# Bonus term of a linear-attention kernel written onto the diagonal of the packed scores instead of added as its own product

### What is the reference?

```python
# r, k, v, w: (4, 8, 768, 48); u: (8, 48)
for t in range(S):
    cur = einsum('bhd,bhe->bhde', u * k[t], v[t])
    y[t] = einsum('bhd,bhde->bhe', r[t], state + cur)
    state = w[t] * state + einsum('bhd,bhe->bhde', k[t], v[t])
x = y.reshape(3072, 384)
h = ((x @ w1) * (x @ w2)) @ w3 @ w_out
out = relu6-gate(h @ w_in) @ w_out2     # g = h * min(max(h + 3, 0), 6) / 6
```

### What does the change do?

The three `cv` products on GpSimd, the `cv` tile, its semaphore and the transposes go. In slot 7 a third predicated copy with a mask of the diagonal puts `coef` into `AS`, ahead of the product of that slot and of the second predicated copy, with waits on `coef` and, behind the product, on the new copy. Set-up makes one more mask.

```diff
-    cv = room("cv", [P, GB, DM], FP32, ruk_at)
-    mtmp = room("mtmp", [P, 2, 2, HALF], FP32, cursor[0])
+    mtmp = room("mtmp", [P, 3, 2, HALF], FP32, cursor[0])
-    mask = room("mask", [P, 2, HALF], U8)
+    mask = room("mask", [P, 3, HALF], U8)
...
             e.wait_ge(pe_S, n)
-            e.wait_ge(pool_cv, n)
...
     def pe_y(pe, g, bb, dst):
-        for kk in range(KD):
-            nc.tensor.matmul(dst[:, kk * T:(kk + 1) * T], cv[:, bb, kk * P:(kk + 1) * P], ident[:], is_transpose=True,
-                             start=(kk == 0), stop=False, skip_group_check=True)
         for p in range(PAIRS):
             nc.tensor.matmul(dst[p % 2 * HALF:(p % 2 + 1) * HALF, p // 2 * T:(p // 2 + 1) * T], state[:, b, p, 0:2 * HD],
-                             X[:, 0, bb * PAIRS + p, :], start=False, stop=False, skip_group_check=True)
+                             X[:, 0, bb * PAIRS + p, :], start=(p < 2), stop=False, skip_group_check=True)
...
-            pe.wait_ge(pool_cv, n + 1)
             pe.wait_ge(act_E, 2 * (n + 1))
...
             e.wait_ge(pool_ruk, n + 1)
-            if n:
-                e.wait_ge(pool_cv, n)
             nc.vector.tensor_reduce(coef[:]...)
...
         elif slot == 7:
             e.wait_ge(act_R, 2 * n + 2)
             e.wait_ge(dve_R, 2 * n + 2)
+            e.wait_ge(dve_coef, n + 1)
+            ln.inc(nc.vector.copy_predicated(
+                AS[:].rearrange("s (o q) t -> s o q t", o=2),
+                mask[:, 2, :].unsqueeze(1).unsqueeze(1).to_broadcast([P, 2, Q, HALF]),
+                spread(coef[:].rearrange("t b (p o) -> t o (b p)", o=2), HALF)))
             update(32).then_inc(dve_X64, 1)
+            ln.wait()
             take(1)
...
-        elif slot == 6:
-            e.wait_ge(dve_coef, n + 1)
-            e.wait_ge(v_in, 48 * (n + 1))
-            lp.inc(nc.gpsimd.tensor_tensor(cv[:, :, 0:H * HD]..., nv[:, 0], spread(coef[:], HD), ALU.mult))
-            for o in range(2):
-                ins = nc.gpsimd.tensor_tensor(cv[:, :, H * HD:]..., nv[:, 1, ...], spread(coef[:, :, o::2], TD), ALU.mult)
...
+                (same, [[HALF, 2], [1, HALF]], -1, ALU.is_ge),
+                (same, [[-HALF, 2], [-1, HALF]], 1, ALU.is_ge)):
```

More of the change, by code:

```diff
@@ L247, in program @@
     pool_link = sem("pool_link")
-    pool_ruk, pool_cv, pool_lo, pool_w12, pool_dec = (
-        sem("pool_" + x) for x in ("ruk", "cv", "lo", "w12", "dec"))
+    pool_ruk, pool_lo, pool_w12, pool_dec = (
+        sem("pool_" + x) for x in ("ruk", "lo", "w12", "dec"))
     HEAD = ((0, D), (HALF, HALF + D))
@@ L635, in pool_round @@
                                     ALU.mult).then_inc(pool_ruk, 1)
-        elif slot == 6:
-            e.wait_ge(dve_coef, n + 1)
-            e.wait_ge(v_in, 48 * (n + 1))
-            lp.inc(nc.gpsimd.tensor_tensor(cv[:, :, 0:H * HD].rearrange("t b (h d) -> t b h d", h=H), nv[:, 0],
-                                           spread(coef[:], HD), ALU.mult))
-            for o in range(2):
[L642 to L647, removed]
         elif slot == 8:
@@ L1156, in _ @@
                                 pattern=[[-1, P]], channel_multiplier=1).then_inc(setup_pool, 1)
-        inside, before = mtmp[:, 0], mtmp[:, 1]
+        inside, before, same = mtmp[:, 0], mtmp[:, 1], mtmp[:, 2]
         lp.inc(nc.gpsimd.memset(mtmp[:], 1.0))
@@ L1163, in _ @@
                 (before, [[HALF, 2], [8, 8], [0, 8]], -1, ALU.is_gt),
-                (before, [[-HALF, 2], [0, HALF]], 1, ALU.is_ge)):
+                (before, [[-HALF, 2], [0, HALF]], 1, ALU.is_ge),
+                (same, [[HALF, 2], [1, HALF]], -1, ALU.is_ge),
+                (same, [[-HALF, 2], [-1, HALF]], 1, ALU.is_ge)):
             lp.wait()
```

### Where does the old version spend its time?

One profiled execution on the slowest core, in us unless ns is written; L12 is line 12 of the kernel. 1 busy time (PEld: TensorE's weight loads), 2 busy tenths in 40 slices (PEclk: granted clock), 3 DMA queues, 4 the chain that ended last, 5 costly groups with the idle time before them and its releaser, 6 DMA issues.

```text
span 953.2 us, 17693 instructions
## 1 busy us (share of the span) xinstructions
PE 916.0 (96%) x7480; PEld 792.7 (83%) x7480; DVE 560.0 (59%) x713; ACT 365.5 (38%) x588; POOL 196.4 (21%) x148
## 2 busy tenths in 40 slices
PE   3887999999999999999999999999999999999998
PEld 2777878878888787887888889999999999999997
DVE  7898879696696876968744553343343333333333
ACT  4556333433434433344334453333333333332323
POOL 4676343332423234223220000000000000000000
PEclk9998999999999999999999999999999999999999
DMA  9950303214133031330113110000000000000000
GB/s 225 230 112 1 67 2 68 47 23 67 16 54 67 2 68 15 54 67 2 18 40 128 45 55 1 22 13 1 34 1 1 34 1 1 33 0 0 33 0 33
DMA packets 133623, 40.03 MB, mean 42 GB/s; under 512 B 125184, under 2 KB 131328, under 8 KB 133168
## 3 DMA queue, kind: packets, MB, share of 16 engines
q1 hardware_dynamic: 132624, 35.66, 17.4%
q10 hardware_dynamic: 864, 3.15, 1.0%
q0 software_dynamic: 64, 0.20, 0.1%
HBM read 34.28 MB, written 4.72 MB: 41 GB/s over the span
## 4 chain that ended last, share of the span: by engine, by line
PE 87%; DVE 8%; ACT 2%; issue 2%; DMA 1%; DVEq 0%; ACTq 0%
PE bank L888 21%; PE bank L670 18%; PE HB L908 11%; PE bank L682 10%; PE bank L908 5%; PE PT L908 5%; DVE X L501 3%; PE HB L325 3%; PE HB L315 2%; PE bank L751 1%; PE HB L409 1%; PE HB L397 1%; PE PT L315 1%; DVE XR L566 1%; PE HB L355 1%
## 5 line engine op out<-in xcount | busy, mean ns | idle before, releaser
L1104 DVE SCALAR_TENSOR_TENSOR graw<-gt,bank 128x512 f32<-128x512 f32 x95 | 65.3, 688 | 179.9 <-ACT gt L997 179.9
L997 ACT ACTIVATE gt<-bank 128x512 f32<-128x512 f32 x95 | 56.7, 597 | 188.4 <-PE bank L888 188.4
L501 DVE TENSOR_TENSOR X<-X,T 128x1024 f32<-128x1024 f32 x72 | 109.6, 1522 | 19.6 <-PE HB L334 18.8
L670 PE MATMUL bank<-xh,w12l 128*128 128x512 f32 x288 | 114.2, 397 | 0.0
L670 PE MATMUL bank<-xl,w12h 128*128 128x512 f32 x288 | 114.0, 396 | 0.0
L888 PE MATMUL bank<-zh,wil 128*128 128x512 f32 x288 | 114.0, 396 | 0.0
L888 PE MATMUL bank<-zl,wih 128*128 128x512 f32 x288 | 113.7, 395 | 0.0
L670 PE MATMUL bank<-xh,w12h 128*128 128x512 f32 x288 | 113.1, 393 | 0.0
L888 PE MATMUL bank<-zh,wih 128*128 128x512 f32 x288 | 111.9, 389 | 0.0
L1106 DVE TENSOR_TENSOR gl<-graw,gh 128x512 fp32r<-128x512 f32 x95 | 65.8, 692 | 66.3 <-ACT gh L1001 66.3
L709 POOL TENSOR_TENSOR abl<-ab,abh 128x512 fp32r<-128x512 f32 x40 | 54.0, 1350 | 186.7 <-ACT abh L705 186.7
(11 more groups left out here) (148 smaller groups left out, 1847.3 us busy)
## 6 DMA issues: line engine op xcount, KB each, us to landing
nw<-in_w SPq DMA_DIRECT2D x12, 384.0 KB, 4.7
nr<-in_r SPq DMA_DIRECT2D x12, 384.0 KB, 3.4
nk<-in_k SPq DMA_DIRECT2D x12, 384.0 KB, 4.8
out_y<-osb SPq DMA_DIRECT2D x24, 192.0 KB, 1.9
nv<-in_v SPq DMA_DIRECT2D x12, 256.0 KB, 3.7
w3n<-in_moe_w ACTq DMA_DIRECT2D x6, 512.0 KB, 4.7
wiraw<-in_moe_w_in SPq DMA_DIRECT2D x1, 3072.0 KB, 11.3
woraw<-in_moe_w_out SPq DMA_DIRECT2D x3, 768.0 KB, 6.1
```

Of the source, the lines that this page charges most:

```text
L501: return nc.vector.tensor_tensor(inner(X, size), inner(X, size), products(size), ALU.mult)
L670: last = nc.tensor.matmul((pa if kind == "a" else pb)[:, :], lhs, (xh, xl, xh)[part][par][:, kk, :], start=(i == 0), stop=(i == UP // 2 - 1))
L997: nc.scalar.activation(gt[:], hb[f % 2][:, :], ACT.Relu, bias=3.0).then_inc(act_t, 1)
L1104: nc.vector.scalar_tensor_tensor(graw[:], gt[:], 6.0, hb[f % 2][:, :], ALU.min, ALU.mult).then_inc(dve_g, 1)
```

### How fast was the old version?

| | |
|---|---|
| time, median of 3 runs | 957.19 us (955.45 to 957.67) |
| profiled execution: its time, its span | 954.92 us, 953.2 us |
| TensorE (PE) busy | 916.0 us, 96% of the span |
| VectorE (DVE) busy | 560.0 us, 59% |
| GpSimd (POOL) busy | 196.4 us, 21% |
| first two rounds, 0 to 118 us | PE busy 88.9 us, DVE 103.1 us |
| ten rounds, 118 to 520 us | PE busy 397.4 us, DVE 291.6 us |
| the `cv` products on POOL (lines 639, 642) | 12.6 + 21.1 us in 36 instructions |

### What was predicted before the run?

TensorE bounds the ten shared rounds, VectorE is fuller in the first two. Ten rounds cost 2 to 6.5 us and win 6.6, the first two lose about 1 us each: near zero, so 957.0 us, range 953.0 to 960.5.

### Faster or slower?

Run time went up by 2.4%.

The changed kernel takes 979.98 us (978.16 to 981.18) where the one before takes 957.11 us (median of four runs): ratio 1.024, 95% interval 1.0218 to 1.0263, slower. The profiled execution took 978.16 us, with a span of 976.4 us.

What follows compares the result with a forecast made beforehand.

Steps and rivals of the forecast that it cites:

- TensorE sets the pace in the ten rounds, and a stop of it is paid: Ten rounds shared with the first feed-forward: TensorE busy 397.4 of 402 us in fixed order, so each stop is paid.
- The transposes are worth 0.66 us a round: TensorE loses two sets of three transposes a round, each 0.33 us on the chain: 7.9 us in twelve rounds.
- The copy takes 1.31 us: VectorE's added predicated copy of 128x1024, right ahead of the second one, estimated at its siblings' 1.31 us.
- The product behind the copy takes 1.70 us at worst, and may win back up to 0.48 us now that GpSimd's cv products are gone: VectorE's product in that slot: 1.70 us beside GpSimd, 1.22 elsewhere; so the second copy ends 0.85 to 1.35 us later.
- what the prediction had summed for them: Ten rounds: stops cost 5 x (0 to 0.4) + 5 x (0.4 to 0.9), or 2 to 6.5 us; transposes win 6.6.
- The second copy ends 0.49 us ahead of the matmuls that wait for it: Slack ahead of TensorE's matmuls across the halves: copy ends at 207.04, they begin at 207.53, leaving stops of 0.4 to 0.9 us.
- a case that the prediction had allowed for in words: Slack below 0.49 us elsewhere, ahead of the matmuls across the halves, would make the sum somewhat worse; no size given.
- A later wait of 0.50 us for ScalarE, in half the rounds, takes that much of a stop back: About half the rounds: TensorE waits 0.50 us for ScalarE later anyway, reducing their stop cost to 0 to 0.4 us.
- Every stop costs its own length: Ten rounds: each TensorE stop for another engine is paid, counted at 0.4 to 0.9 us before ScalarE's wait offsets some.
- The first two rounds cost about 1 us each beyond what their transposes give back: First two rounds, VectorE fuller at 103.1 of 118 us: about 1 us each lost beyond the transposes' 1.3 us together.

### Why was the prediction wrong?

The forecast was 957.0 us, no measurable change, from two sums that cancelled: TensorE saves its transposes and pays for stops behind a later second copy. The changed kernel took 979.98 us, 2.4% slower.

**Main cause.** VectorE's new predicated copy (1.30 us) stands ahead of a product and of the second copy of scores, for whose end TensorE's matmuls across the halves (the scores between the two halves of a chunk) wait. It pushes the product into a GpSimd subtraction, which runs earlier now because the cv products ahead of it are gone; the product takes 2.30 us instead of 1.70. The second copy comes about 1.85 us later, TensorE stops for 1.36 to 1.61 us in each of the ten rounds that it shares with the first feed-forward (15.1 us in all), and behind the stop of every second round its clock falls from 2.4 to 1.2 GHz, which costs 7.4 us more. The saved transposes give 6.4 us back. That makes 16.1 of the 16.75 us that the ten rounds lose; the first two rounds lose another 6.4 us. With the copy left out the kernel took 951.44 us; with the subtraction alone held back behind the product, 962.48 us; with useless matmuls in the stop, 972.63 us; with the new copy behind the second one, 957.91 us.

- **TensorE sets the pace in the ten rounds, and a stop of it is paid: right.** Two rounds grew from 78.70 to 82.05 us, about the stops (2.97 us) and the slow matmuls (1.48 us) less the transposes (1.28 us).
- **The transposes are worth 0.66 us a round: right.** Without them, and without the copy, two rounds were 1.28 us shorter.
- **The copy takes 1.31 us: right in the ten rounds.** Its median is 1.308 us.
- **The product behind the copy takes 1.70 us at worst, and may win back up to 0.48 us now that GpSimd's cv products are gone: wrong, and the step that failed first.** The prediction saw the subtraction move up and yet took the product's old 1.70 us as the worst case. But in those 1.70 us it had to sit out only the last 0.61 us of a cv product; of the subtraction it has to sit out 1.22 us, and loses 0.60 us more. So the delay of the second copy was 1.85 us, not 0.85 to 1.35. With the subtraction held back the product took 1.21 us, the stops came to 0.3 to 0.55 us, and the ten rounds were 1.65 us faster than in the kernel before, inside what the prediction had summed for them (0.1 to 4.6 us faster). So this meeting, with the slow clock that follows from it, is worth 18.4 us.
- **The second copy ends 0.49 us ahead of the matmuls that wait for it: true of half the rounds.** It was read from one round; in the other kind the second copy ended 0.23 us ahead, a case that the prediction had allowed for in words.
- **A later wait of 0.50 us for ScalarE, in half the rounds, takes that much of a stop back: wrong.** That wait, at the transposes of k, did go (2.5 us before), but in the same rounds TensorE now waits at the products of y for ScalarE's copies of k, which stand behind work that waits for VectorE (2.8 us in all).
- **Every stop costs its own length: wrong.** The slow matmuls behind the stops were left out of the sum, and they cost half as much as the stops themselves (7.4 us against 15.1).
- **The first two rounds cost about 1 us each beyond what their transposes give back: too little.** They lost 6.4 us, and in the two other profiles whose code for these rounds is the same (the subtraction held back, useless matmuls in the stop) 9.3 and 5.0 us. TensorE's stops for the second copy there rose from 1.7 to 6.2 us, and its mean granted clock from 0 to 118 us fell from 0.94 to 0.88. There VectorE meets longer GpSimd instructions (one of the new copies took 3.38 us), and even with the copy left out these rounds were 1.3 us longer than before; which meeting costs what was not separated. The loss in these two rounds is why the kernel with the subtraction held back is still slower than the one before.

### What carries over to other kernels?

Work that is taken off an engine beside the critical path lets its next instruction start earlier; ask which instruction of a neighbour it will now run beside, and who waits for that one. Where two operands of a VectorE instruction come from SBUF, price it by what GpSimd has just begun, not by the mean of its row. Put added work behind the instruction that the pacing engine waits for, and count for a stop of TensorE not only its length but slower matmuls that may follow it.

### What did the runs show of the hardware?

- **In the ten rounds whoever began first kept the other out until it was done.** VectorE's product (two inputs from SBUF) took 1.22 us when it began ahead of GpSimd's subtraction, which then took 1.54 us instead of 1.29; it took 2.30 us when it began 0.37 us behind it, and ended 1.08 us after it. The Trainium skill, SBUF — State Buffer, section "Who interferes with whom", states that a VectorE instruction with two SBUF inputs contends with a GpSimd instruction that reads SBUF, and that issue order decides who blocks; the trace agrees, with these numbers.
- **Predicated copies were held by GpSimd only with mask and data both in SBUF.** All 24 copies of scores out of PSUM took 1.27 to 1.32 us after the change; one that began at 46.90 us lay wholly within a GpSimd instruction of 3.48 us. The copy of `coef`, with mask and data both in SBUF, had a median of 1.31 us but took 3.38 us once, when it began 0.15 us behind a GpSimd instruction of 2.38 us. The two kinds of copy differ in their layouts too, so that the source is the reason is likely but not shown alone.
- **The clock fell after short stops, but not after all of them.** Behind stops of 1.58 to 1.61 us in every second round the matmuls went at half speed for most of the next 5 us. Behind those of 1.36 and 1.37 us, and once behind 1.59 us, the clock stayed at full, so the length of the stop alone does not decide; what else does stays open. With stops of 0.3 to 0.55 us (the subtraction held back) the mean clock from 118 to 520 us was 1.00. The Trainium skill, TensorE: Matmul & The Clock Gate, section "What's actually happening", names activity as what lifts the throttle; the useless matmuls, which kept the clock at 1.00, agree with that.
